# Block means of the first batch by TensorE, and an attention pipeline three half tiles ahead instead of two

### What is the reference?

```python
B, H, S, D = 4, 8, 768, 64
k_sum = k.reshape(B, H, nb, 32, D).max(axis=3)      # nb = 24
v_sum = v.reshape(B, H, nb, 32, D).mean(axis=3)
scores_l = scale * q @ k.T, kept where |i - j| < 16
scores_s = scale * q @ k_sum.T + log(32)
a = softmax over both (divided by sum + 1e-9)
x = a @ concat([v, v_sum])                           # 3072 rows of 512
# mixture 1: rows with x @ w_skip > 0 get x + gate * relu(x @ w1[e]) @ w2[e], e = argmax(x @ w_gate)
# mixture 2: greedy assignment by logit, 384 tokens to each of 8 experts, relu(x @ w1[e]) @ w2[e]
```

### What was edited?

The first batch's block means are computed by six matmuls of a banded matrix (1/32 in the columns of its blocks) with the batch's value rows, loaded as rows; the result is copied from PSUM into the window tiles of half tiles 0 and 1, and from there by DMA into the next four. The pieces of the later batches come in another order of the input (two heads of a pair side by side), so their folding on GpSimd has one step fewer and one addition across the two halves. Scores, masks, exponentials and inversions are issued three half tiles ahead (`LEAD`), with a fourth buffer of probabilities and a third of the inverses. The buffers of scores, masked scores and row sums stay at two. Two of the first keys' loads go to ScalarE's queue, and the loads of later windows wait for the rows. The block maxima of the next batch come one half tile earlier.

```diff
...
@@ -176,7 +184,8 @@
     WK = QH + 2 * WINDOW
     W = WK + NB
     VR = 6
-    PR = 3
+    PR = 4
+    LEAD = 3
     QR = 4
     RR = 4
     RUN = W // 2
...
@@ -253,6 +262,7 @@
         mix = sb("mix", [P, 8192])
         shared = sb("shared", [P, 4 * 512 + 2 * DM])
         nv = 2 * BLOCK * D
+        rows_first = weights01[:, 0:TB * DM].rearrange("p (j n) -> p j n", j=TB)
         v_blocks = [weights01[:, i * nv:(i + 1) * nv].rearrange("p (g x) -> p g x", g=2) for i in range(2)]
 
         key_at, edge_at, keys, edges = [], [], [], []
@@ -264,10 +274,11 @@
         kmaxT = [part(HP, NB) for _ in range(2)]
         qbd = [part(HP, 2, QH, 2) for _ in range(QR)]
         masks = part(3, W)
-        probs = [part(HP, W) for _ in range(PR)]
+        probs = [part(HP, W) for _ in range(PR - 1)]
+        probs.append(weights01[:, WEIGHTS:WEIGHTS + HP * W].rearrange("p (h w) -> p h w", h=HP))
         vwin = [mix[:, i * DM:(i + 1) * DM] for i in range(VR)]
-        v_mean = [mix[:, VR * DM + i * 2 * D:VR * DM + (i + 1) * 2 * D].rearrange("p (g d) -> p g d", g=2)
-                  for i in range(2)]
+        v_mean = [mix[:, VR * DM + i * 2 * D:VR * DM + (i + 1) * 2 * D] for i in range(2)]
+        bands = part(2 * NB - 4)
         pT = [shared[:, 512 * i:512 * (i + 1)] for i in range(2)]
         xT_att = [shared[:, 1024 + 512 * i:1024 + 512 * (i + 1)].rearrange("p (c n) -> p c n", c=C) for i in range(2)]
         masked = [shared[:, 2048 + HP * W * i:2048 + HP * W * (i + 1)].rearrange("p (c n) -> p c n", c=HP)
...
@@ -462,16 +473,7 @@
         def v_ready(g):
 
             m = g // VR
-            return 16 * (m + 1) + 16 * (m // 2 + 1) + (48 if g % VR < 2 else 0)
-
-        def means_at(g, a_):
-
-            return (vwin[g % VR][WK:W, :].rearrange("n (g a d) -> n g a d", g=2, d=D)[:, :, a_, :],
-                    v_mean[0][a_ * NB:(a_ + 1) * NB])
-
-        def vsum_rows(b, a_):
-
-            return vsum_dram[b].rearrange("n (g a d) -> a n g d", g=2, d=D)[a_]
+            return 16 * (m + 1) + 16 * (m // 2) + (16 if g % VR >= 2 else 0)
 
         def kmax_count(b):
 
...
@@ -522,25 +524,18 @@
             load_k(0, 0)
             load_k(0, 1)
             load_queries(0)
-            load_k(0, 2)
-            load_k(0, 3)
             load_window(0)
+            load_queries(1)
             load_window(1)
-            load_queries(1)
-            load_window(2)
-            load_window(3)
-            load_queries(2)
-            sp.wait_ge(s.v_mean_made, 2)
-            for a_ in range(HB // NB):
-                to, of = means_at(0, a_)
-                sp.dma_start(to, of).then_inc(v_in[0], 16)
-            keep_means(0)
-            for g in range(4, VR):
+            sp.wait_ge(s.rows_early, 16)
+            sp.wait_ge(s.rows_late, 16)
+            for g in range(2, VR):
                 load_window(g)
-            load_queries(3)
-            sp.wait_ge(s.v_sum_out, 64)
+                if g % 2:
+                    load_queries(g // 2 + 1)
+            sp.wait_ge(s.means_first, 1)
             for g in range(2, VR):
-                load_means(g)
+                sp.dma_start(vwin[g][WK:W, :], vwin[0][WK:W, :]).then_inc(v_in[g], 16)
             sp.dma_start(gate_weights[:, :, :].rearrange("p c e -> p (c e)"), gates_packed).then_inc(s.gates_in, 16)
             for h in range(HP):
                 load_k(1, h)
...
@@ -654,10 +649,15 @@
                 v_links[0] += 1
                 pool.wait_ge(s.v_chain, v_links[0])
 
-            def average(b, groups):
-                if b >= 2:
-                    pool.wait_ge(s.v_sum_out, 64 * (b - 1))
-                nc.gpsimd.tensor_scalar(v_mean[b % 2][0:HB, groups, :], v_blocks[b % 2][0:HB, groups, 0:D], 1.0 / BLOCK, None,
+            def average(b):
+                x = v_blocks[b % 2]
+                nc.gpsimd.tensor_tensor(out=x[0:HB, 0, 0:2 * D], in0=x[0:HB, 0, 0:2 * D], in1=x[0:HB, 1, 0:2 * D], op=ALU.add
+                                        ).then_inc(s.v_chain, 1)
+                v_links[0] += 1
+                pool.wait_ge(s.v_chain, v_links[0])
+                if b >= 3:
+                    pool.wait_ge(s.v_sum_out, 16 * (b - 2))
+                nc.gpsimd.tensor_scalar(v_mean[b % 2][0:HB, :], x[0:HB, 0, 0:2 * D], 1.0 / BLOCK, None,
                                         ALU.mult).then_inc(s.v_mean_made, 1)
 
             def put_edges(b, hs):
@@ -677,10 +677,10 @@
 
                 pool.wait_ge(s.inv_made, g + 1)
                 x = probs[g % PR]
-                inv = row_inv[:, g % 2, :].rearrange("p (h o) -> p h o", o=1).to_broadcast([P, HP, W])
+                inv = row_inv[:, g % 3, :].rearrange("p (h o) -> p h o", o=1).to_broadcast([P, HP, W])
                 nc.gpsimd.tensor_tensor(out=x, in0=x, in1=inv, op=ALU.mult).then_inc(s.p_scaled, 1)
 
-            FOLDS = 5
+            FOLDS = 4
             for h in range(HP):
                 put_edges(0, slice(h, h + 1))
                 pool.wait_ge(s.kmax, h + 1)
...
@@ -952,11 +954,18 @@
                 last.then_inc(s.gates_done, 1)
 
             pe.wait_ge(s.identity, 1)
-            score(0)
-            score(1)
+            for g in range(LEAD):
+                score(g)
+            pe.wait_ge(s.bands_made, 4)
+            for j in range(TB):
+                if j % 3 == 0:
+                    pe.wait_ge((s.rows_early, s.rows_late)[j // 3], 16)
+                last = mm(qx[WK:W, :], bands[:, NB - 4 - 4 * j:2 * NB - 4 - 4 * j], rows_first[:, j, :],
+                          start=(j == 0), stop=(j == TB - 1))
+            last.then_inc(s.first_sums, 1)
             for g in range(HT + 2):
-                if g + 2 < HT:
-                    score(g + 2)
+                if g + LEAD < HT:
+                    score(g + LEAD)
                 if g < HT:
                     turn_p(g)
                 if 1 <= g <= HT:
@@ -1237,17 +1246,11 @@
             a = nc.scalar
             credit(act, s.hidden_made, s.xpT_made, s.hidden2_s, s.y2_s, s.x2T_made)
 
-            def load_blocks(group):
-                act.dma_start(v_blocks[0][0:HB, group, :],
-                              v[0].rearrange("h (n t) d -> (h n) (t d)", t=BLOCK)[group * HB:(group + 1) * HB, :]
-                              ).then_inc(blocks_in[2 * group], 16)
-
             def load_piece(b, i):
 
-                group, lo = 2 * i // PIECES, i % (PIECES // 2) * (2 * BLOCK * D // PIECES)
-                hi = lo + 2 * BLOCK * D // PIECES
-                act.dma_start(v_blocks[b % 2][0:HB, group, lo:hi],
-                              v[b].rearrange("h (n t) d -> (h n) (t d)", t=BLOCK)[group * HB:(group + 1) * HB, lo:hi]
+                wide = nv // PIECES
+                group, lo, hi = 2 * i // PIECES, i * wide, (i + 1) * wide
+                act.dma_start(v_blocks[b % 2].rearrange("p g x -> p (g x)")[0:HB, lo:hi], v_blocked[b, :, lo:hi]
                               ).then_inc(blocks_in[b % 2 + 2 * group], 16)
 
             def exps(g):
@@ -1287,20 +1290,22 @@
                 act.dma_start(w2_at, moe_w2.rearrange("e (c p) f -> p (e c) f", p=P)[:, 2 * n:2 * n + 2, :]
                               ).then_inc((s.first_weights, s.second_weights)[e], 16)
 
-            for group in range(2):
-                load_blocks(group)
-            act.wait_ge(s.v_mean_made, 2)
-            for a_ in range(HB // NB):
-                to, of = means_at(1, a_)
-                act.dma_start(to, of).then_inc(v_in[1], 16)
-            exps(0)
-            exps(1)
+            for h in (2, 3):
+                act.dma_start(keys[0][:, h, :], k_turned[0, :, h, :]).then_inc(s.k_in[h], 16)
+            for j in (0, 3):
+                act.dma_start(rows_first[:, j:j + 3, :],
+                              v_rows[0, WINDOW + j * P:WINDOW + (j + 3) * P, :].rearrange("(j p) n -> p j n", p=P)
+                              ).then_inc((s.rows_early, s.rows_late)[j // 3], 16)
+            for g in range(LEAD):
+                exps(g)
+            act.wait_ge(s.means_first, 1)
+            a.copy(vwin[1][WK:W, :], vwin[0][WK:W, :]).then_inc(s.means_second, 1)
             for g in range(HT + 2):
                 if g < PIECES // 2:
                     load_piece(1, 2 * g)
                     load_piece(1, 2 * g + 1)
-                if g + 2 < HT:
-                    exps(g + 2)
+                if g + LEAD < HT:
+                    exps(g + LEAD)
                 if g % 2 == 1 and g <= HT:
                     put_xT(g - 1)
                 if g % 2 == 1 and g >= 3:
@@ -1308,11 +1313,14 @@
                 after = g - PIECES_AT
                 if 0 <= after and after // NH + 2 < B and after % NH < PIECES:
                     if after % NH == 0:
-                        act.wait_ge(s.v_mean_made, after // NH + 2)
+                        if after < NH:
+                            act.wait_ge(s.first_sums, 1)
+                        else:
+                            act.wait_ge(s.v_mean_made, after // NH)
```

(108 more changed lines are left out.)

### What did one profiled run look like?

How to read it: one execution, slowest core, us unless ns; L and a number is a source line. 1 busy time by engine, 2 the same in 40 slices (tenths; PEclk the granted TensorE clock), 3 DMA queues, 4 the chain that set the end, 5 groups by cost and what they waited for, 6 DMA issues and landing times.

```text
span 762.3 us, 15442 instructions
## 1 busy us (share of the span) xinstructions
PE 673.4 (88%) x5250; PEld 469.1 (62%) x5250; DVE 364.1 (48%) x1529; ACT 183.5 (24%) x638; POOL 204.3 (27%) x279
## 2 busy tenths in 40 slices
PE   0679898897799999942799999999999999999995
PEld 0568787786699998831564554645555555454552
DVE  6568888687332222257656374473654636300000
ACT  0457676671121112200010211102111111111210
POOL 5276768631333332320102102021020210320001
PEclk9889999999999999965599999999999999999998
DMA  9697988586690659310607034070340702570000
GB/s 231 142 261 211 283 237 252 156 291 211 235 368 25 244 190 408 136 10 24 221 22 279 28 136 156 14 278 28 112 181 14 276 31 87 206 278 15 28 14 28
DMA packets 63451, 120.89 MB, mean 159 GB/s; under 512 B 9940, under 2 KB 22236, under 8 KB 63208
## 3 DMA queue, kind: packets, MB, share of 16 engines
q1 hardware_dynamic: 51368, 89.16, 35.2%
q10 hardware_dynamic: 6480, 14.73, 6.3%
q0 software_dynamic: 5552, 16.31, 6.1%
HBM read 105.95 MB, written 15.80 MB: 160 GB/s over the span
## 4 chain that ended last, share of the span: by engine, by line
PE 73%; DVE 8%; DMA 8%; POOL 5%; issue 4%; ACT 1%; ACTq 1%; POOLq 0%; DVEq 0%; SPq 0%
PE bank L1188 23%; PE bank L1203 22%; PE bank L1047 5%; PE bank L1032 5%; PE bank L904 3%; PE bank L1117 3%; PE bank L926 2%; POOL weights L651 2%; PE bank L914 2%; POOL scratch L681 2%; DMA rows<-mix,idx_out 2%; DMA mix<-rows,idx_in 2%; DMA scratch<-in_k_turned 1%; PE bank L1150 1%; PE bank L937 1%
## 5 line engine op out<-in xcount | busy, mean ns | idle before, releaser
L1188 PE MATMUL bank<-scratch,weights 128*128 128x384 f32 x512 | 177.0, 500 | 0.2 <-issue 0.2
L1203 PE MATMUL bank<-weights,scratch 128*128 128x512 f32 x384 | 175.2, 601 | 0.0
L1188 PEld LDWEIGHTS bank<-scratch,weights 128*128 128x128 f32 x512 | 94.9, 193 | 62.5 <-issue 9.9
L1203 PEld LDWEIGHTS bank<-weights,scratch 128*128 128x128 f32 x384 | 69.8, 190 | 70.5 <-issue 68.3
L1261 ACT ACTIVATE scratch<-shared,neg_max 128x120 f32<-128x120 f32 x192 | 73.4, 383 | 45.7 <-DVE neg_max L1402 23.9
L904 PE MATMUL bank<-scratch 128*128 128x120 f32 x384 | 58.9, 301 | 21.7 <-POOL scratch L687 19.9
L1364 ACT ACTIVATE scratch<-bank 128x384 f32<-128x384 f32 x64 | 31.4, 490 | 152.9 <-PE bank L1188 152.9
L904 PEld LDWEIGHTS bank<-scratch 128*128 128x128 f32 x384 | 52.8, 211 | 22.9 <-issue 20.1
L855 POOL DMA_INDIRECT out<-scratch,idx x24 | 24.3, 1014 | 149.0 <-ACT scratch L1370 147.2
L681 POOL TENSOR_TENSOR scratch<-scratch,row_inv 128x480 f32<-128x480 f32 x48 | 47.3, 986 | 56.3 <-DVE row_inv L1412 55.4
L1402 DVE CUSTOM_DVE_ANT_0 shared<-bank,scratch 128x120 f32<-128x120 f32 x192 | 42.7, 279 | 25.4 <-PE bank L904 23.8
(11 more groups left out here) (250 smaller groups left out, 877.4 us busy)
## 6 DMA issues: line engine op xcount, KB each, us to landing
weights<-in_moe_w SPq DMA_DIRECT2D x20, 2048.0 KB, 7.7
scratch<-in_moe_w SPq DMA_DIRECT2D x8, 2048.0 KB, 17.5
mix<-in_v_rows SPq DMA_DIRECT2D x48, 192.0 KB
weights<-in_moe_w ACTq DMA_DIRECT2D x16, 512.0 KB, 5.3
scratch<-in_k_turned SPq DMA_DIRECT2D x16, 400.0 KB, 7.8
scratch<-in_q_turned SPq DMA_DIRECT2D x48, 128.0 KB, 5.5
weights<-in_v ACTq DMA_DIRECT2D x24, 192.0 KB, 4.9
rows<-row SPq DMA_DIRECT2D x12, 272.0 KB, 3.9
```

The costliest lines, as they stand in the source:

```text
L1188: last = mm(hb2[f % 2][:, 0:CAP], w1_sb[odd][:, c, f * P:(f + 1) * P], xT2[odd][:, c, :], start=(c == 0), stop=(c == C - 1), skip_group_ch ...
L1203: last = mm(yb2[c % 2][:, :], hT2[odd][:, f, c * P:(c + 1) * P], w2_sb[odd][:, f, :], start=(f == 0), stop=(f == FC - 1), skip_group_check ...
```

### How long did it take before?

| | before |
|---|---|
| median time, us | 762.04 |
| profiled execution, us (its span) | 764.25 (762.3) |
| PE, DVE, ACT, POOL busy over the span | 88%, 48%, 24%, 27% |
| turns of probabilities (`bank<-ident,scratch`), first to last start | 30.3 to 173.8 us |
| undisturbed starts of three scalings by POOL | 65.34, 67.96, 70.53 us |
| DMA in the first 60 us | 12.43 MB, mean 207 GB/s |

### What did the forecast say?

Until 30 us the start was taken to bound the kernel, then attention with TensorE's waits for GpSimd's scaling. The sum was 762 - 7 (start) - 5 (lead) = 750 us, with 742 to 758 us holding it 8 times in 10.

### Did it help?

Run time went down by 2.4%.

The changed kernel took 744.09 us (median of 4 runs, 741.74 to 744.81) against 760.63 us of the kernel before (758.29 to 762.7, 4 runs): ratio 0.9756, 95% interval 0.9720 to 0.9792. (The ratios in this document are those on record; they are not the quotient of the two medians, which is 0.9783 here and lies in the interval.) The profiled execution took 743.53 us, its span is 741.5 us. The profiled execution of the kernel before, 764.25 us, is longer than all four of its times above, so the two traces lie 20.8 us apart and the medians 16.5 us.

The account below looks back on a forecast made before the run.

Parts of the forecast that it names:

- The sum's parts at the start: Start of attention: first scores near 15 us, six matmuls about 4 us on TensorE, first turn near 20 us.
- The lead: In attention: three tiles of lead hide part of 18 us of scaling waits; with loads limiting the pace, minus 5 us.
- 18 us of scaling waits: In attention before the change: TensorE's waits for GpSimd's scaling, taken as the 18 us between 143 and 125 us.
- the undisturbed pace: In attention: 2.6 us per half tile, at which 48 half tiles need 125 us, where they turn in 143 us.
- a faster pace meets the loads: In attention: DMA share already 0.86 at 60 to 80 us, so the gain there is held to minus 5 us.
- Behind attention: After attention to the kernel's end: nothing changes.
- The way to the other side: In attention: denser TensorE work spreads granted clock 0.83, lead only shifts waits; 768 us; slower by over 1% given 0.04.
- the start's term: Start of attention: about 8 us sooner, second batch's blocks about 7 us sooner, most of it survives; minus 7 us.

### Why was the prediction right, and what of it was not?

**The main cause is the start.** With a lead of two and the rest of the change the kernel took 751.05 us against 762.7 us (ratio 0.9865), and the last turn of probabilities in attention came at 161.7 us instead of 173.4: 11.7 us of the change's 16.4 us in attention. Before, VectorE folded the first batch's values between its block maxima and ScalarE issued copies of the means ahead of its first exponential, so the first scaling came at 29.2 us, and from 20 to 30 us the DMA engines moved 45 GB/s. After, the scaling begins at 16.0 us and the engines move 170 GB/s there. I had forecast 7 us for this, out of 8 us at the start of attention, too little. The first turn came 8.6 us sooner with the lead of two (21.6 for 30.3 us), and nothing of it was lost: the advance was 9.4 us at half tile 5 (35.1 for 44.5 us), 10.1 us at half tile 36 and 11.7 us at the last. Of the growth, 1.5 us is TensorE's clock in the trace of the kernel before: both kernels wait 2.2 us for GpSimd ahead of half tile 37, and behind it the next turn takes 4.1 us in the one and 2.6 us in the other. Which part of the start does how much (the folds taken off VectorE, the copies off ScalarE, the loads in another order) was not run apart.

**The sum's parts at the start were half right.** The first scores were forecast near 15 us and came at 10.95. The sums were put at 4 us of TensorE and cost 5.33, and since the third half tile's scores and the sums both go first, the first turn came at 22.5 us where I had said 20; the forecast that attention starts about 8 us sooner fits it (7.8 us). The length of the sums cost nothing in the end: with only two of the six matmuls the first turn was 2.9 us sooner and the last 0.3 us. What comes behind absorbed it, and it was the loads of GpSimd's pieces, not the wait for queries: that kernel was still 4.3 us ahead at half tile 16 and 0.3 us at half tile 18, where GpSimd waited 4.77 us for the third batch's pieces.

**The lead: 5 us forecast, 4.6 us found in the traces, and most of it at the end.** Set back to two, it moves the last turn from 157.0 to 161.7 us; at half tile 36 the two kernels were 0.4 us apart. (By the medians, 751.05 and 744.09 us, the lead is worth 7.0 us, by the two ratios 8 us, each ratio with an interval of 3 us to either side; so its size is less sure than its place.) The forecast took the lead to hide part of 18 us of scaling waits. Of these, 5.7 us lay ahead of the first turn and were the start's, so that the 18 us of waits and the 18 us by which 48 half tiles exceeded the undisturbed pace matched by chance: 12.3 us of waits were behind the first turn. 13.4 us of such waits stood in the kernel with a lead of two, and 4.5 us with three. So the lead hid 9 us of them and gave about half of that back in other waits; that the rest came to 5 us is in part luck. In the last eleven half tiles the change needs 26.1 us and the same kernel with a lead of two 30.3 us; with the old start it is 25.9 against 31.9 us. There GpSimd makes constants between two scalings and no folds wait for loads, so a third half tile in store covers it: TensorE's waits of 2.25 us and 1.04 us for scaling in the kernel with a lead of two are gone. About one us of these differences is only that the kernel with the longer lead has one more half tile scored by then (a score is 0.95 us).

**Ahead of that, loads took the gain back, as forecast in kind.** I had said that a faster pace meets the loads. It did, in two places, and at the first the reason was the order of the loads and not their sum. A third thing beside them was no load at all. First, the fifth tile's queries are issued behind 1.6 MB of keys on the same queue; they are issued at 29.7 us and land at 39.8 us. A lead of three wants them a half tile sooner, and the advance falls from 9.8 us to 2.8 us there. With those queries issued ahead of the keys the wait of 6.1 us went, and the last turn came 7.4 us sooner, at 149.6 us. The time was 739.8 us. No run put the queries first with a lead of two, whose wait for them is 2.0 us. The Trainium skill ("DMA: Bandwidth & Descriptors", on two DMAs through the same engine) says that within one queue of an engine descriptors start in order; this trace agrees, with 10.1 us from issue to landing for 256 KB behind the keys. Second, the pieces for GpSimd's folds are issued at fixed half tiles while the lead lets GpSimd come for them one half tile sooner: GpSimd waits 8.5 us for them in the change, 13.1 us with the lead alone and 2.1 us with a lead of two. Taking most of these waits away, by issuing the pieces two half tiles earlier, brought nothing in time, in the change as in the lead alone. In the change VectorE, with two block maxima of 0.9 us each between its copies, was next: TensorE's wait for its copies rose from 0.9 to 6.0 us.

Third, with the lead alone put into the kernel before (ratio 0.9952, 0.9915 to 0.9989), the block maxima of the next batch stayed where a lead of two wants them. TensorE then waited 1.3 to 1.8 us at each of the three later batches for GpSimd's copy of them, 4.9 us in all and the first of them with slow matmuls behind (scores of 2.06 us), and the kernel stood 3.8 us behind the kernel before at half tile 10 and 3.9 us at 36. With the pieces issued earlier it still stood 3.3 us behind at half tile 10 and 1.8 us at 36. The change issues the maxima one half tile earlier and has no such wait. So the lead alone was not the whole lead, and its 0.5% is no measure of what a third half tile brings in the kernel before; no run gave it the maxima in time.

**Behind attention it was not quite nothing.** 4.4 us more went there in the traces (588.9 us from the last turn to the end before, 584.5 us after), and the profile shows where most of it is: mixture 2 begins in the kernel before with TensorE at the lower clock. This is its stretch of 6 us at that point, granted clock 0.50, which is the level of 1.2 GHz:

```profile
376.00:382.00 6.00, 5.57 (x23) 3.23 (x21) 2.71 (x7) 0.35 (x1) 0.00 (x0) 0.50 0.93 329
```

and the same point in the changed kernel at 2.4 GHz:

```profile
359.00:361.00 2.00, 1.82 (x7) 1.08 (x8) 1.76 (x6) 0.00 (x0) 0.00 (x0) 1.00 0.84 276
```

The first ten matmuls with an expert's `w1` took 5.95 us before and 3.49 us after. No part of the change acts there. In the five other traces with the same routing the stretch behind attention took 584.0 to 586.9 us, so the kernel before's trace is the long one and the change should be credited with less than these 4.4 us. By the medians the whole gain is 16.5 us, by the ratio 18.6 us, so how much of it lies behind attention is not settled.

**The way to the other side did not open.** It was that denser work would bring the low clock to the rest of attention. TensorE did get denser, and the granted clock was 1.00 from 60 to 160 us in the change, where the kernel before had 0.91 from 120 to 160 us. The low clock stood where TensorE had been waiting. Here is the granted clock (third number from the end) in two such stretches of the changed kernel, the first within the wait of 6.1 us for queries and the second right behind it, and then the recovery:

```profile
38.00:40.00 2.00, 0.16 (x1) 0.16 (x1) 0.00 (x0) 0.00 (x0) 1.59 (x2) 0.50 1.14 209
40.00:42.00 2.00, 2.00 (x10) 2.00 (x11) 0.06 (x1) 0.00 (x0) 0.00 (x0) 0.50 1.09 271
...
46.00:48.00 2.00, 2.00 (x40) 1.80 (x39) 1.44 (x11) 1.06 (x6) 1.49 (x4) 0.92 0.01 2
```

The first scores after that wait took 2.06 us, against 1.10 to 1.20 us at 2.4 GHz. So waits cost twice. In the kernel before, the 2.24 us wait at 144 us was followed by a granted clock of 0.61 and 0.53 in the next two stretches of 2 us, and the next turn took 4.1 us to come; with a lead of two the same wait of 2.25 us was followed by 2.6 us and a clock of 1.00. It is not rare: in the traces of the eight kernels TensorE has twelve waits of 1.8 to 2.9 us in attention, and behind ten of them the clock fell to 0.50, or near it (0.53). The Trainium skill ("TensorE: Matmul & The Clock Gate", what's actually happening) has it that the low clock is the default and activity releases it; the rows behind the waits agree, with 0.50 until 46 us and 0.92 from 46 to 48 us. For the start these traces are not clear: the profile reads 1.00 there, before the first matmul as well, and yet the first 24 matmuls of scores, which began at 10.95 us in the change, took 5.29 us, nearly the pace of the 8 in 2.06 us at 0.50.

The whole: 750 us was forecast, 744.1 measured, and as a gain 12 us was forecast and 16.5 us measured (the kernel before came out at 760.6 us beside the change, for the 762.0 us that the sum began with). The part that was missing is the start's term, 7 us for what measured 10 to 12 us.

### To carry to other kernels

When a deeper pipeline is put in, move what feeds it by the same number of steps: here queries and pieces were loaded on a timetable made for a lead of two, and an order of loads on one queue gave back 7 us of a 10 us advance. Side work counts too: with the lead alone, maxima left where they were cost TensorE 4.9 us of waits. Look for a stretch where the DMA engines idle behind a start-up chain; filling it pays for every tile that comes after. A wait that goes need not bring time: look at which engine has its next thing in program order just behind, as VectorE's copies behind its block maxima.

### What did the hardware show?

- Matmuls at the start were not the cost that their length says: 2.9 us less of TensorE ahead of the first turn moved the end of attention by 0.3 us.
- TensorE's granted clock fell to 0.50 (1.2 GHz) after the wait of 6.1 us, and to 0.50 to 0.53 after ten of twelve waits of 1.8 to 2.9 us; one of 2.25 us and one of 1.81 us left it at 1.00. After the long one the next half tile's scores took 2.06 us against 1.10 to 1.20 us, and the clock read 0.50 for 6 us more with TensorE busy.
- The clock at the start of mixture 2 differed between executions of code that was the same there, and was worth 2.5 us in the first ten matmuls (5.95 against 3.49 us).
- Where means are changed, the routing changes, and the whole time says nothing: 715 us with four of six sums left out was mixture 1 at 114.6 us instead of 140.1.
